# An FFT convolution and two feed-forward layers in fp32: the sixth block product moved within a step, the norm's squares in smaller pieces, part 2's first rounding moved

**Profiler page.** One profiled execution on the slowest core, in us unless ns is written; L12 is line 12 of the kernel. 1 busy time (PEld: TensorE's weight loads), 2 busy tenths in 40 slices (PEclk: granted clock), 3 DMA queues, 4 the chain that ended last, 5 costly groups with the idle time before them and its releaser, 6 DMA issues.

```text
span 1212.1 us, 22107 instructions
## 1 busy us (share of the span) xinstructions
PE 1176.9 (97%) x7792; PEld 1061.5 (88%) x7792; DVE 937.1 (77%) x1353; ACT 814.8 (67%) x1329; POOL 277.8 (23%) x284
## 2 busy tenths in 40 slices
PE   8986999999999999999999999999999999999997
PEld 5656999999999999999989889999999999999997
DVE  5788978878778787787877667778777778777776
ACT  3475665665656656666565567887788778778776
POOL 7676634433443334432211000000000000000000
PEclk9997999999999999999999999999999999999999
DMA  9862011203112021120000640111011000101100
GB/s 319 258 197 83 23 44 53 89 20 97 45 53 96 36 74 50 48 87 18 1 19 29 275 148 1 36 35 35 1 34 34 17 17 34 34 0 34 36 18 18
DMA packets 37748, 77.06 MB, mean 64 GB/s; under 512 B 3360, under 2 KB 24480, under 8 KB 37024
## 3 DMA queue, kind: packets, MB, share of 16 engines
q1 hardware_dynamic: 37664, 75.95, 18.9%
HBM read 45.79 MB, written 30.15 MB: 63 GB/s over the span
## 4 chain that ended last, share of the span: by engine, by line
PE 88%; DVE 4%; issue 3%; POOL 2%; ACT 1%; DMA 1%; SPq 0%; DVEq 0%; ACTq 0%; POOLq 0%
PE bank L516 21%; PE bank L518 21%; PE bank L517 21%; PE bank L714 6%; PE bank L713 6%; PE bank L712 6%; PE bank L498 2%; PE bank L465 1%; PE bank L486 1%; PE bank L476 1%; DVE h L1138 1%; DVE h_lo L1143 1%; POOL gv_lo L1346 1%; POOL spec L1339 1%; DMA f<-filt 1%
## 5 line engine op out<-in xcount | busy, mean ns | idle before, releaser
L516 PE MATMUL bank<-xn_hi,gv_hi 128*128 128x250 f32 (+1 forms) x1008 | 286.5, 284 | 3.8 <-DVE xn_lo L1104 2.6
L517 PE MATMUL bank<-xn_lo,gv_hi 128*128 128x250 f32 (+1 forms) x1008 | 283.3, 281 | 0.0
L518 PE MATMUL bank<-xn_hi,gv_lo 128*128 128x250 f32 (+1 forms) x1008 | 282.4, 280 | 0.0
L935 ACT CAST rt_hi<-right 128x750 fp32r<-128x750 f32 (+1 forms) x192 | 177.5, 930 | 82.5 <-DVE right L1203 53.2
L1211 DVE TENSOR_TENSOR rt_lo<-right,rt_hi 128x750 fp32r<-128x750 f32 (+1 forms) x192 | 204.6, 1072 | 25.9 <-ACT rt_hi L935 22.6
L516 PEld LDWEIGHTS bank<-xn_hi,gv_hi 128*128 128x128 f32 x1008 | 191.8, 190 | 12.9 <-issue 3.8
L517 PEld LDWEIGHTS bank<-xn_lo,gv_hi 128*128 128x128 f32 x1008 | 192.1, 191 | 8.0 <-issue 0.6
L518 PEld LDWEIGHTS bank<-xn_hi,gv_lo 128*128 128x128 f32 x1008 | 192.5, 191 | 0.0
L714 PE MATMUL bank<-rt_hi,out_both 128*128 128x250 f32 (+1 forms) x672 | 187.9, 280 | 0.0
L713 PE MATMUL bank<-rt_lo,out_both 128*128 128x250 f32 (+1 forms) x672 | 187.1, 278 | 0.0
L827 ACT CAST h_hi<-h 128x500 fp32r<-128x500 f32 (+1 forms) x144 | 88.4, 614 | 144.1 <-DVE h L1131 90.9
(11 more groups left out here) (109 smaller groups left out, 2178.1 us busy)
## 6 DMA issues: line engine op xcount, KB each, us to landing
out_both<-wrec SPq DMA_DIRECT2D x8, 896.0 KB, 8.4
x_ring<-x SPq DMA_DIRECT2D x16, 384.0 KB, 7.7
f<-filt SPq DMA_DIRECT2D x8, 768.0 KB, 10.0
by_j<-w_b SPq DMA_DIRECT2D x4, 1536.0 KB, 6.3
z_ring<-by_j SPq DMA_DIRECT2D x32, 192.0 KB, 4.1
mid<-staged SPq DMA_DIRECT2D x20, 250.0 KB, 2.4
yin<-mid SPq DMA_DIRECT2D x10, 500.0 KB, 3.7
out<-staged SPq DMA_DIRECT2D x20, 250.0 KB, 2.1
```

The lines of the kernel that those rows point to most:

```text
L516: nc.tensor.matmul(acc, hi, xh, start=first, stop=False, skip_group_check=shared)
L517: nc.tensor.matmul(acc, hi, xl, start=False, stop=False, skip_group_check=shared)
L518: return nc.tensor.matmul(acc, lo, xh, start=False, stop=final, skip_group_check=shared)
L935: nc.scalar.copy(rt_hi[p % 2][:, a0:a1, 0:h], right[p % 2][:, a0 + 1:a1 + 1, 0:h]).then_inc((rh1_done, rh2_done)[part], 1)
```

**Starting point.**

| what | before |
|---|---|
| median time of three runs | 1220.29 us |
| profiled execution, its own time | 1213.9 us |
| its span in the profile | 1212.1 us |
| TensorE matmul (PE) busy | 1176.9 us (97%) |
| VectorE (DVE) busy | 937.1 us (77%) |
| ScalarE (ACT) busy | 814.8 us (67%) |
| GpSimd (POOL) busy | 277.8 us (23%) |
| granted TensorE clock | 0.992 |
| mean of the subtraction h_lo (L1143, 128x500), 144 times | 924 ns |
| squares of a tile in one instruction (L1356, 128x1000), median | 1855 ns |

**Task.**

```python
# x: (2, 3008, 256); a circular convolution along the sequence, by FFT
y = irfft(rfft(x, axis=1) * (filt_r + 1j * filt_i), axis=1).reshape(6016, 256)
# layer 1: RMS norm, then a gated layer, d_ff = 1536
xn = y / sqrt(mean(y * y) + 1e-6) * rms_g
h = silu(xn @ w_gate) * (xn @ w_val)
x2 = h @ w_out
# layer 2, d_ff = 2048
g = s * maximum(x2 @ w_in2, 0) ** 2 + b
out = g @ w_out2
```

**Patch.** In the loop over steps the call of the sixth product moves from behind the third down product to a place ahead of the first one. The squares, their sums over the halves and the low part of the sums on GpSimd are done in pieces of half a tile's columns (250), and the semaphore counts follow. Part 2's first rounding, x2_high on ScalarE and x2_low on VectorE, moves from behind the last step into steps 3 and 4 of the last tile.

```diff
--- before.py
+++ after.py
@@ -501,7 +501,7 @@
 
             def sums(t):
                 b = 7 if t == 0 else 6
-                pe.wait_ge(ssl_done, t + 1)
+                pe.wait_ge(ssl_done, 2 * t + 2)
                 if t == 0:
                     pe.wait_ge(y_done, 5)
                 elif t == 1:
@@ -663,13 +663,13 @@
                 t, j = divmod(g, PAIRS1)
                 open1(g)
                 seventh(g - 1)
+                sixth(g)
                 down(g - 2, 0, 0)
                 down(g - 2, 0, 1)
                 if j == 1 and t + 1 < TILES2:
                     sums(t + 1)
                 close1(g - 1)
                 down(g - 2, 1, 0)
-                sixth(g)
                 fifth(g)
                 down(g - 2, 1, 1)
                 if run_at(g):
@@ -995,6 +995,8 @@
                     xn_high(t + 1, 1)
                 if j == 5 and t + 1 < TILES2:
                     xn_high(t + 1, 2)
+                if j == 3 and t + 1 == TILES2:
+                    x2_high(0, 0)
                 if t == 0:
                     for c in range(2 * j + 3, min(2 * j + 5, C1)):
                         gv_high(c)
@@ -1004,7 +1006,6 @@
                 high(g - 1, 1)
                 if t and j == 1:
                     out1(t - 1)
-            x2_high(0, 0)
             keep3(STEPS - 1)
             high(STEPS - 1, 0)
             silu(STEPS - 1, 1)
@@ -1266,6 +1267,8 @@
                 if j == 4 and following:
                     normalise(t + 1, 1)
                 sum22(g - 1)
+                if j == 4 and not following:
+                    x2_low(0, 0)
                 if j == 2 and following:
                     invert(t + 1, 1, 5)
                 if j == 3 and following:
@@ -1285,7 +1288,6 @@
                     xn_mixed(t + 1, 2)
                     xn_mixed(t + 1, 3)
             low(STEPS - 2, 1)
-            x2_low(0, 0)
             bias()
             dve.wait_ge(xl_done, 4 * TILES2)
             nc.vector.memset(rt_hi[0][:, BLOCKS2].bitcast(F32), 0.0).then_inc(zero_set, 1)
@@ -1352,21 +1354,29 @@
                     gp.wait_ge(s3_mm, 2 * ALL)
                 elif t >= 2:
                     gp.wait_ge(m3, PAIRS1 * (t - 1))
-                cols = y[:, :, ring(t)]
-                nc.gpsimd.tensor_tensor(sq[t % 2][:, :, 0:2 * half2(t)], cols, cols, ALU.mult).then_inc(sq_done, 1)
+                w, first = half2(t), ring(t).start
+                for i in range(2):
+                    for k in range(HALVES):
+                        part = y[:, k, first + i * w:first + (i + 1) * w]
+                        nc.gpsimd.tensor_tensor(sq[t % 2][:, k, i * w:(i + 1) * w], part, part, ALU.mult).then_inc(sq_done, 1)
 
             def square_sum(t):
-                gp.wait_ge(sq_done, t + 1)
-                s0, s1 = (sq[t % 2][:, k, 0:2 * half2(t)] for k in range(HALVES))
-                nc.gpsimd.tensor_tensor(s0, s0, s1, ALU.add).then_inc(ss_done, 1)
+                w = half2(t)
+                for i in range(2):
+                    gp.wait_ge(sq_done, 4 * t + 2 * i + 2)
+                    s0, s1 = (sq[t % 2][:, k, i * w:(i + 1) * w] for k in range(HALVES))
+                    nc.gpsimd.tensor_tensor(s0, s0, s1, ALU.add).then_inc(ss_done, 1)
 
             def square_split(t):
-                cols = slice(0, 2 * half2(t))
-                gp.wait_ge(ss_done, t + 1)
+                w = half2(t)
+                cols = slice(0, 2 * w)
+                gp.wait_ge(ss_done, 2 * t + 2)
                 nc.gpsimd.tensor_copy(ss_hi[t % 2][:, cols], sq[t % 2][:, 0, cols]).then_inc(ssh_done, 1)
                 gp.wait_ge(ssh_done, t + 1)
-                nc.gpsimd.tensor_tensor(ss_lo[t % 2][:, cols], sq[t % 2][:, 0, cols], ss_hi[t % 2][:, cols].bitcast(F32),
-                                        ALU.subtract).then_inc(ssl_done, 1)
+                for i in range(2):
+                    cols = slice(i * w, (i + 1) * w)
+                    nc.gpsimd.tensor_tensor(ss_lo[t % 2][:, cols], sq[t % 2][:, 0, cols], ss_hi[t % 2][:, cols].bitcast(F32),
+                                            ALU.subtract).then_inc(ssl_done, 1)
 
             def xn_low(t, part):
 
```

**Estimate beforehand.** The prediction took TensorE, busy for 97% of the span, to bound the kernel. Its terms -11.1 + 29.4 + 1 = +19.3 us took 1220.3 to about 1239.5 us, range 1226 to 1249.

**Outcome.** The edit cost 1.2% of the run time.

The changed kernel took 1232.71 us (median of four runs, 1230.09 to 1234.15) against 1220.12 us (four runs) before: the medians differ by +12.6 us. The ratio on record, 1.0118 with a 95% interval of 1.0098 to 1.0137, is not the quotient of these medians (1.0103); it stands for +14.4 us, with 12.0 to 16.7 as its interval. The forecast was 1239.5 us, range 1226 to 1249.

A forecast was written before the change was run, and what follows sets the result against it.

The forecast's parts named there:

- The stall: Fifth product, overwriting the bank sum12 reads, waits for sum12 of the step before: 0.42 us in 70 steps, +29.4 us.
- The sixth product ahead: In each step, the moved product stays between close1 and the next down products, so by itself gives h_lo nothing.
- The waits removed: TensorE's waits for h_lo near tile starts (9.2 us) and part 2's first rounding (1.9 us) go: -11.1 us.
- the one for GpSimd at the early tiles: More and longer GpSimd instructions at the early tiles, where TensorE already waits for them: +1 us.
- The strongest way to the other side: In most steps the stall is hidden, two removed waits remain: about 1211 us; chance of faster by over 0.2%, 0.08.

**Why the prediction was right, and its sum somewhat too high.**

**The main cause.** The change lost time since the fifth block product now stands only one down product (three matmuls, 0.68 us) behind product 3, while it has to wait until sum12, a VectorE addition, has read product 3 out of the same PSUM bank. From the start of product 3's last matmul the fifth can't start for 1.12 us, and the matmuls in between fill 0.81. The missing 0.31 us and a slower restart of TensorE, 0.10 us, cost 0.42 us in each of 69 steps, 29 us. With the sixth product moved alone the kernel took 27.3 us more than before; with the fifth and sixth merely swapped in their old place, 24.2 us more; with a second down product put between product 3 and the fifth in the changed kernel the waits for sum12 vanished and the kernel took 3.1 us less than before.

**The stall: forecast 0.42 us in 70 steps, 29.4 us.** The forecast compared the moment at which sum12 frees the bank with the start that the fifth product would have without it. The mechanism and size held: 0.42 us, and the profile of the changed kernel has 69 such waits. The wait row shows only 11.2 us in all, 0.16 each; the rest is hidden in the pipeline part of the matmul before (0.15 us) and in the slower restart (0.10). To price a wait, compare starts of matmuls with their normal distance (0.12 us at 250 columns, 0.23 at 500). The forecast reached the right sum with a wrong split, and that is luck: it took 0.15 us from the end of the VectorE instruction to the matmul, where 0.05 was measured, and nothing for the restart, 0.10. It also said that sum12 can't start sooner since it waits for product 3. That held, but VectorE would not have let it start sooner either: its instruction for product 4 ended at 305.71, and sum12 started at 305.72.

**The sixth product ahead gives nothing to the h_lo chain.** That chain makes the low part h_lo, for which a down product waits. The forecast said that the matmuls between product 4, which starts the chain, and that down product are the same in either order. That held in the main: with the move alone all nine waits were left, 3.1 us instead of 9.2, and the new stall accounts for 0.42 us of each. But with the fifth and sixth merely swapped, and so the same stall, 5.4 us were left; the front place is worth the difference, 2.3 us, and the forecast had zero. Why it is worth that was not tested. The forecast also left out what the front place costs: the sixth product then comes late behind ScalarE's copy of product 1, for 3.2 us in all with the move alone and 0.9 us in the changed kernel.

**The waits removed: forecast -11.1 us.** Both went, the nine for h_lo and the one for part 2's first rounding. The early rounding brought -2.4 us alone. The forecast put the slow VectorE subtractions beside GpSimd's squares; that is so for the first of a tile's start (1.76 us), while the one whose end let TensorE go on (1.65 us) ran beside the low part of the sums, at the end of a chain that was late already. The pieces removed pauses that cost more than their row says: 0.92 us of idle time is 1.07 us between starts and 0.07 us of slower restart, 1.14 in all. A tile from sums to sums takes 49.05 us before and 50.50 after, +1.45 us; six stalls and one pause give 6 x 0.42 - 1.14 = +1.38.

**Where the forecast was too high: +19.3 us forecast, +12.6 us measured by the medians and +14.4 by the ratio.** The stage in which the change acts, from the first block product to the first out product, grew by 15.8 us in the profiles. Two terms of the sum were off. The first is the one for GpSimd at the early tiles, put at +1 us. These waits of TensorE before, whole span, bear on it:

```profile
PE bank L486 <- POOL spec L1339: 6.2, 3, 4.5
PE bank L516 <- issue: 2.9, 3, 1.3
PE bank L512 <- POOL ss_lo L1368: 1.6, 1, 1.6
```

The wait that the forecast thought of, for GpSimd's low part of the norm's sums (ss_lo), did grow, from 1.6 to 4.3 us at tile 1, and one of 0.8 us came up at the last tile. But two others shrank: the 2.9 us that the profile puts down to issue, ahead of down products of the first tiles, are gone, and the longest wait for the spectra's sums on GpSimd (spec) fell from 4.5 to 3.2 us. That makes 2.8 - 2.9 - 1.3 = -1.4 us at the early tiles. Up to the sums for tile 2 the two kernels differ by only 0.8 us (74.8 and 75.5), five stalls (2.1 us) included.

The second is the size of the removed waits, read from the idle column: at full price they are 8 x 1.14 and 2.1 us for h_lo, together 11.2, and 2.2 for the rounding, so 13.4 us and not 11.1. With 69 stalls of 0.42 (29.0), -13.4, the early tiles (-1.4), the last tile's sums (+0.8) and the sixth product's late starts (+0.9) the sum is +15.9, against the 15.8 of the profiles. The 15.8 us lie inside the interval of the timed ratio (12.0 to 16.7 us), and a second timing of the changed kernel gave +14.8 us. The start of part 1, which moves by up to 4.5 us from one profile to another, is part of every timing, so what lies between 12.6 and 15.8 can't be told.

**The strongest way to the other side** was that the stall be hidden, with about 1211 us. It was not: 69 steps of 72 show it. Without the move, the two other parts do reach -7.9 us, so the direction hung on the moved product alone.

**GpSimd and VectorE.** Beside GpSimd instructions of 500 to 1000 columns a VectorE instruction with both operands in SBUF took 1.65 to 1.79 us instead of 0.68; beside pieces of 250 columns 1.0 to 1.08 us. With only the squares in pieces, the one beside them took 1.08 us, the one beside the whole sum 1.65: VectorE is held to the end of the GpSimd instruction under way, and then needs 0.53 us more. In the kernel before, all 37 h_lo subtractions (L1143) and products with c (L1138) of over 1.2 us between 200 and 720 us end 0.53 or 0.54 us behind the end of a GpSimd instruction. The Trainium skill, SBUF — State Buffer, section "Who interferes with whom", has it that a VectorE instruction with two SBUF inputs contends with a GpSimd instruction that reads SBUF, and that this contention is an exclusive lock; the trace agrees, with 213.69 us as the end of the one and 214.22 as the end of the other.

**What to carry to other kernels.**

Before moving a block of matmuls forward, list what it separated: each pair "result read out of a bank, bank written again" needs its distance in matmul time at least as long as the reader's wait, duration and signal, here 0.81 us against 1.12, both from the start of the last matmul of the result. In this kernel, whose TensorE is busy for 97%, the shortfall of 0.31 us was paid in full every step, with 0.10 us of restart on top, and the profile's wait row shows less than half of the two. Splitting GpSimd's instructions frees VectorE but lengthens GpSimd's own chain (3.16 us for four squares against 1.85 for one): split only those beside which VectorE is late. Here the squares alone in pieces gave -11.4 us, all three operations -7.3 us.

**What the runs showed of the hardware that was not expected.**

A matmul of 250 columns that starts after a wait is followed by the next 0.22 to 0.23 us later instead of 0.12, even after a pause of 0.13 us (starts at 223.01, 223.26 and 223.48 in the changed kernel with the fourth down product ahead of the fifth product). Each of these short stops so costs 0.10 us on top of itself. Where the matmul behind the stop has 500 columns, the next came 0.30 us later instead of 0.23 (312.04 and 312.34 in the kernel before), 0.07 us.

From the end of a VectorE or ScalarE instruction to the start of the matmul that waited for it, 0.05 us were measured in these short stalls (306.40 to 306.45, 223.21 to 223.26), against 0.15 us at the longer wait in the kernel before.
